# Attention gates: a first tile made ahead, output gates by tanh inside the loop, constants moved into waits

### What does this kernel compute?

```python
# B, H, S, D = 4, 8, 768, 40; per step t:
m_new = np.maximum(f_gate[:, :, t] + m, i_gate[:, :, t])
f_stab = np.exp(f_gate[:, :, t] + m - m_new)
i_stab = np.exp(i_gate[:, :, t] - m_new)
C = f_stab * C + i_stab * np.einsum('bhd,bhe->bhde', vt, kt)
n = f_stab * n + i_stab * kt
denom = np.maximum(np.abs(nq), 1.0)                 # nq = n . q
o = 1.0 / (1.0 + np.exp(-o_gate[:, :, t]))
y[:, :, t] = o * (C @ qt) / denom
# then: moe(x = y) with capacity-limited routing, then moe2 with softmax routing
```

### Which lines change?

The output gates are loaded by the sync queue, one batch and tile at a time, behind the loads of q, k and v. Their sigmoid becomes `0.5 * tanh(x / 2) + 0.5`, two ScalarE passes of 320 columns, done in the loop in every second step. Columns, parts and transposes of the gates are made for the first 128 positions before the loop (`spans[0]`), and for the other 640 in its steps -2 to 0; the parts are cast by ScalarE and no longer by GpSimd, the columns are made by VectorE and no longer by GpSimd. Clearing `qD` is shared between GpSimd and ScalarE, `C` and `xs` are cleared by VectorE. The constants of the routing are made after the loop. TensorE gets matmuls on constants whose results nobody reads (`busy`): 9 and 4 before the loop, 4 in step -1, 8 and 3 around the last transposes.

```diff
--- before.py
+++ after.py
@@ -95,8 +95,6 @@
     V, d = nc.vector, dve.drain
     dve.wait_ge(sh.lists_made, 6 + NE)
     V.tensor_tensor(sh.code_t[:, :], sh.ident[:, 0:NE], sh.pow4[:, :], ALU.mult)
-    for g in range(2):
-        V.tensor_scalar(sh.prefix[:, g, NT:], sh.slot_col[:, 0:1].to_broadcast([P, 2]), 0.5, None, ALU.mult)
     d()
     V.tensor_reduce(sh.code_p[:, :], sh.code_t[:, :], AX.X, ALU.add)
     d()
@@ -105,6 +103,13 @@
     V.scalar_tensor_tensor(sh.code_p[:, :], sh.code_p[:, :], 0.0, sh.code_p[:, :], ALU.is_equal, ALU.add)
 
 
+def routing_ends(nc, act, sh):
+
+    act.wait_ge(sh.lists_made, 6 + NE)
+    for g in range(2):
+        nc.scalar.activation(sh.prefix[:, g, NT:], sh.slot_col[:, 0:1].to_broadcast([P, 2]), ACT.Copy, scale=0.5)
+
+
 def attention(nc, a, sh):
 
     with ExitStack() as ctx:
@@ -113,11 +118,13 @@
         X = sb("X", [P, NT + 1, DM])
 
         bands = [slice(i * BH, (i + 1) * BH) for i in range(3)]
+        upto = [slice(0, (3 - i) * BH) for i in range(3)]
         gate = sb("gate", [3 * BH, 2, S])
         ig, fg = gate[:, 0, :], gate[:, 1, :]
         m, lf, G, col, rm = (sb(x, [3 * BH, S]) for x in ("m", "lf", "G", "col", "rm"))
         rest = [sb(f"rest{i}", [3 * BH, S]) for i in range(2)]
-        G_parts, part = sb("G_parts", [3 * BH, S], BF), sb("part", [3 * BH, S], BF)
+        spans = [slice(0, P), slice(P, S)]
+        G_parts = sb("G_parts", [3 * BH, S], BF)
         pick_row = sb("pick_row", [3 * BH, BH], BF)
         mask = sb("mask", [P, P])
         eG, colT = sb("eG", [P, NC * BH]), sb("colT", [P, NC * BH])
@@ -135,14 +142,17 @@
         den, rden, scaled = sb("den", [P, HU]), sb("rden", [P, QB, HU]), sb("scaled", [P, 2, HU, D])
         xs = sb("xs", [P, B, DM])
         xT = sb("xT", [P, 3, P])
-        p_G, p_S, p_O, p_L = bank[1:3], bank[3:5], bank[5:7], bank[7]
+        p_T, p_G, p_S, p_O, p_L = bank[0], bank[1:3], bank[3:5], bank[5:7], bank[7]
         halves = [slice(PW * j, PW * j + D) for j in range(2)]
 
-        in_gate, in_wg, consts, m_done, G_done, rest_done, col_done, parts_done, gates_T, colT_done, eG_done, pg, dg = (
-            sem(x) for x in ("in_gate", "in_wg", "consts", "m_done", "G_done", "rest_done", "col_done", "parts_done", "gates_T",
-                             "colT_done", "eG_done", "pg", "dg"))
+        in_gate, in_wg, consts, pg, dg, gate_half = (sem(x) for x in ("in_gate", "in_wg", "consts", "pg", "dg", "gate_half"))
+        lf_zero, act_carry = sem("lf_zero"), sem("act_carry")
+        half_zeroed = sem("half_zeroed")
+        m_done, sum_done, lf_done, G_done, part_done, rest_done, col_half, col_done, gates_T, colT_done, eG_done, rm_done = (
+            sem(x) for x in ("m_done", "sum_done", "lf_done", "G_done", "part_done", "rest_done", "col_half", "col_done", "gates_T",
+                             "colT_done", "eG_done", "rm_done"))
         in_qk, in_v = ([sem(f"in_{n}{b}") for b in range(B)] for n in ("qk", "v"))
-        in_o = [sem(f"in_o{c}") for c in range(NC)]
+        in_o = [sem(f"in_o{b}") for b in range(B)]
         gate_o, zeroed = sem("gate_o"), sem("zeroed")
         G_psum, S_psum, O_psum, xT_psum, L_psum = pe_sems = [
             sem(x) for x in ("G_psum", "S_psum", "O_psum", "xT_psum", "L_psum")]
@@ -156,9 +166,13 @@
 
         block = ctx.enter_context(nc.Block())
 
-
         @block.sync
         def _(sp):
+            def gate_load(c, b):
+
+                sp.dma_start(X[:, bass.ds(c * B + b + 1, 1), :].rearrange("p i n -> p (i n)"),
+                             a["o_gate"][bass.ds(c * P, P), b * DM:(b + 1) * DM]).then_inc(in_o[b], 16)
+
             def tile_load(c, b, first):
                 if not first:
 
@@ -187,12 +201,19 @@
                 sp.sem_inc(x, 32)
             sp.dma_start(gate[:, :, :].rearrange("p g t -> p (g t)"), a["gates"]).then_inc(in_gate, 16)
             tile_load(0, 0, True)
+            tile_load(0, 1, True)
+            gate_load(0, 0)
             sp.dma_start(wg[:, :, :, :].rearrange("p g j e -> p (g j e)"), a["w_gates"]).then_inc(in_wg, 16)
-            for b in range(1, B):
+            for b in range(2, B):
                 tile_load(0, b, True)
+                gate_load(0, b - 1)
+            gate_load(0, B - 1)
             with sp.Fori(1, NC) as c:
                 for b in range(B):
                     tile_load(c, b, False)
+
+                    sp.wait_ge(gate_o, c * B - B + b + 1)
+                    gate_load(c, b)
                     keep_x(c - 1, b)
             for b in range(B):
                 keep_x(NC - 1, b)
@@ -206,33 +227,14 @@
             nc.gpsimd.memset(rm[:, :], 1.0).then_inc(pg, 1)
             nc.gpsimd.memset(mask[:, :], 0.0).then_inc(pg, 1)
             pool.wait_ge(pg, 2)
-
-            nc.gpsimd.memset(rm[:, :].rearrange("p (c t) -> p c t", t=P)[:, :, 0:1], 0.0).then_inc(consts, 1)
-            pool.wait_ge(consts, 1)
-            for j in range(2):
-                nc.gpsimd.memset(qD[PW * (1 - j):PW * (2 - j), :, :, j, :], 0.0).then_inc(zeroed, 1)
-                pool.wait_ge(zeroed, j + 1)
-            nc.gpsimd.memset(C[:, :, :, :], 0.0).then_inc(consts, 1)
-            nc.gpsimd.memset(v[:, :, :, D:V1], 1.0).then_inc(consts, 1)
-            nc.gpsimd.memset(xs[:, B - 1, :], 0.0).then_inc(consts, 1)
-
+            nc.gpsimd.memset(rm[:, :].rearrange("p (c t) -> p c t", t=P)[:, :, 0:1], 0.0).then_inc(rm_done, 1)
             nc.gpsimd.affine_select(out=mask[:, :], in_=mask[:, :], pattern=[[1, P]], compare_op=ALU.is_ge,
                                     fill=NEG, base=0, channel_multiplier=-1).then_inc(pg, 1)
+            pool.wait_ge(rm_done, 1)
             pool.wait_ge(pg, 3)
-            routing_constants(nc, sh)
-            pool.wait_ge(m_done, 1)
-            nc.gpsimd.tensor_tensor(col[:, :], ig, m[:, :], ALU.subtract).then_inc(pg, 1)
-            pool.wait_ge(G_done, 1)
-            pool.wait_ge(pg, 4)
-            nc.gpsimd.tensor_tensor(col[:, :], col[:, :], G[:, :], ALU.subtract).then_inc(col_done, 1)
-            pool.wait_ge(col_done, 1)
-            for i, band in enumerate(bands):
-                if i:
-                    pool.wait_ge(rest_done, i)
-                    pool.wait_ge(parts_done, i)
-                nc.gpsimd.tensor_copy(G_parts[band, :], (G, *rest)[i][band, :]).then_inc(parts_done, 1)
-            pool.wait_ge(parts_done, 3)
-            pool.wait_ge(colT_done, 1)
+            nc.gpsimd.memset(qD[PW:, :, :, 0, :], 0.0).then_inc(zeroed, 1)
+            pool.wait_ge(zeroed, 1)
+            nc.gpsimd.memset(v[:, :, :, D:V1], 1.0).then_inc(consts, 1)
 
             def col_mask(c, k):
 
@@ -248,7 +250,7 @@
                 b, h0 = k // 2, k % 2 * HU
                 wait_done(pool, W_done, u)
                 pool.wait_ge(in_v[b], c * 16 + 16)
-                pool.wait_ge(consts, 4)
+                pool.wait_ge(consts, 3)
                 wait_done(pool, O_psum, u - QB)
                 nc.gpsimd.tensor_tensor(wv[:, k % QB, :, :], v[:, b, h0:h0 + HU, :],
                                         W[:, k % QB, :, P - 1:P].to_broadcast([P, HU, V1]), ALU.mult).then_inc(wv_done, 1)
@@ -267,6 +269,7 @@
                 wait_done(pool, rd_done, u)
                 nc.gpsimd.tensor_tensor(scaled[:, par, :, :], num[:, k % QB, :, 0:D],
                                         rden[:, k % QB, :].unsqueeze(2).to_broadcast([P, HU, D]), ALU.mult).then_inc(scaled_done, 1)
+                pool.wait_ge(gate_o, c * B + b + 1)
                 pool.wait_ge(X_in[b], 32 * c + 32)
                 wait_done(pool, xT_psum, c * B + b - B)
                 wait_done(pool, scaled_done, u)
@@ -275,6 +278,8 @@
                                         ALU.mult).then_inc(y_done, 1)
 
             def step(c, k, last):
+                if k == UPC - 3:
+                    pool.wait_ge(colT_done, 2)
                 if not (last and k + 3 >= UPC):
                     col_mask(c, k + 3)
                 if not (last and k + 2 >= UPC):
@@ -284,9 +289,10 @@
                 if k >= 0:
                     finished(c, k)
 
+            pool.wait_ge(colT_done, 1)
             col_mask(0, 0)
-            pool.wait_ge(gate_o, NT)
             steps(pool, step)
+            routing_constants(nc, sh)
 
         @block.scalar
         def _(act):
@@ -309,25 +315,57 @@
                 nc.scalar.activation(xT[:, 0:2, :].rearrange("p j t -> p (j t)"), p_L[:, 0:2 * P], ACT.Copy).then_inc(xT_done, 1)
                 nc.scalar.activation(xT[0:KT[2][1], 2, :], p_L[0:KT[2][1], 2 * P:3 * P], ACT.Copy).then_inc(xT_done, 1)
 
+            def gate_columns(n):
+
+                width = (BH, (NC - 1) * BH)[n]
+                act.wait_ge(gates_T, n + 1)
+                nc.scalar.activation(colT[:, n * BH:n * BH + width], p_T[:, n * BH:n * BH + width], ACT.Copy).then_inc(colT_done, 1)
+                nc.scalar.activation(eG[:, n * BH:n * BH + width], p_T[:, (NC + n) * BH:(NC + n) * BH + width], ACT.Exp).then_inc(eG_done, 1)
+
```

(150 more changed lines are left out.)

### What does the profiler show before the change?

One profiled execution on the slowest core, in us unless ns is written; L12 is line 12 of the kernel. 1 busy time (PEld: TensorE's weight loads), 2 busy tenths in 40 slices (PEclk: granted clock), 3 DMA queues, 4 the chain that ended last, 5 costly groups with the idle time before them and its releaser, 6 DMA issues. The chain is left out here.

```text
span 810.2 us, 16421 instructions
## 1 busy us (share of the span) xinstructions
PE 707.8 (87%) x4855; PEld 627.9 (78%) x4855; DVE 549.8 (68%) x1666; ACT 294.2 (36%) x743; POOL 341.0 (42%) x484
## 2 busy tenths in 40 slices
PE   0799999999435799888899999987999999999996
PEld 0699999999324695776777887873989899899996
DVE  5569899998677777777888756464536366455652
ACT  4322222222013442241635446451524255344440
POOL 7568887787003322140615326342324134240441
PEclk9999999999557999999999999999999999999998
DMA  8956667761642423231343352344653335451610
GB/s 274 176 155 187 190 184 188 194 187 38 206 124 65 158 80 95 79 119 62 79 136 120 103 173 88 134 145 159 221 157 117 119 108 165 148 164 57 201 35 19
DMA packets 99639, 109.56 MB, mean 135 GB/s; under 512 B 39053, under 2 KB 83726, under 8 KB 99568
## 3 DMA queue, kind: packets, MB, share of 16 engines
q1 hardware_dynamic: 88384, 84.27, 36.2%
q0 software_dynamic: 4080, 12.61, 4.8%
q10 hardware_dynamic: 7104, 11.80, 4.4%
HBM read 89.45 MB, written 20.02 MB: 135 GB/s over the span
## 5 line engine op out<-in xcount | busy, mean ns | idle before, releaser
L566 POOL TENSOR_TENSOR parts_w2l<-all_w,parts_w2h 128x320 fp32r<-128x320 f32 x128 | 111.8, 898 | 275.6 <-ACT parts_w2h L553 275.2
L640 DVE SCALAR_TENSOR_TENSOR l_hl<-bank,l_hh 128x384 fp32r<-128x384 f32 (+1 forms) x138 | 78.0, 566 | 93.4 <-ACT l_hh L636 92.0
L636 ACT ACTIVATE l_hh<-bank 128x384 fp32r<-128x384 f32 (+1 forms) x138 | 69.0, 500 | 132.6 <-PE bank L607 127.9
L603 PE MATMUL bank<-l_xh,parts_w1h 128*128 128x384 f32 x256 | 89.5, 350 | 11.2 <-DVE l_hl L640 9.8
L604 PE MATMUL bank<-l_xl,parts_w1h 128*128 128x384 f32 x256 | 86.3, 337 | 0.0
L605 PE MATMUL bank<-l_xh,parts_w1l 128*128 128x384 f32 x256 | 86.3, 337 | 0.0
L560 DVE TENSOR_TENSOR parts_w1l<-all_w,parts_w1h 128x384 fp32r<-128x384 f32 x128 | 77.6, 638 | 1.1 <-ACT parts_w1h L546 0.7
L627 PE MATMUL bank<-parts_w2h,l_hh 128*128 128x320 f32 x232 | 75.1, 324 | 0.7 <-DVE l_hl L640 0.5
L628 PE MATMUL bank<-parts_w2l,l_hh 128*128 128x320 f32 x232 | 72.3, 312 | 0.0
L629 PE MATMUL bank<-parts_w2h,l_hl 128*128 128x320 f32 x232 | 72.3, 312 | 0.0
L1434 PE MATMUL bank<-parts_w2h,l_hh 128*128 128x320 f32 x192 | 67.5, 351 | 3.5 <-issue 1.9
(11 more groups left out here) (269 smaller groups left out, 1728.9 us busy)
## 6 DMA issues: line engine op xcount, KB each, us to landing
all_w<-in_moe_w SPq DMA_DIRECT2D x16, 1024.0 KB, 5.4
all_w<-in_moe_w SPq DMA_DIRECT2D x10, 1280.0 KB
all_w<-in_moe_w SPq DMA_DIRECT2D x32, 256.0 KB, 6.4
all_w<-in_moe_w ACTq DMA_DIRECT2D x6, 1280.0 KB
att_kT<-in_kT SPq DMA_DIRECT2D x24, 256.0 KB, 2.8
att_qD<-in_qT SPq DMA_DIRECT2D x48, 128.0 KB, 3.1
att_qT<-in_qT SPq DMA_DIRECT2D x24, 256.0 KB, 3.2
rows<-parts_pad SPq DMA_DIRECT2D x8, 483.0 KB, 7.1
```

Source lines behind the costliest of these rows:

```text
L566: ops.tensor_tensor(sh.w2l[:, r, p, :], sh.w2[:, p, :], sh.w2h[:, r, p, :].bitcast(FP), ALU.subtract).then_inc(sh.w2_low, 1)
L603: T.matmul(dst, sh.w1h[:, r, k, f], xh[:, k, :], start=k == 0, stop=False)
L636: return nc.scalar.activation(hh, src, ACT.Relu)
L640: return nc.vector.scalar_tensor_tensor(hl, src, 0.0, hh.bitcast(FP), ALU.max, ALU.subtract)
```

### How fast was the old version?

| | |
|---|---|
| Time, median of 3 executions | 804.6 us (804.33 to 815.23) |
| Profiled execution, its own time | 811.87 us |
| Span of the profiled execution | 810.2 us |
| TensorE (PE) busy | 707.8 us, 87% |
| VectorE (DVE) busy | 549.8 us, 68% |
| ScalarE (ACT) busy | 294.2 us, 36% |
| GpSimd (POOL) busy | 341.0 us, 42% |

### What was predicted before the run?

The prediction took a serial chain to bound the loop's start and TensorE, busy 41.8 of 42 us, the loop. Terms: 804.6 - 7.5 - 8 + 0.5 = 789.6; it predicted 789.5 us, 8 in 10 between 783 and 800.

### Faster or slower?

New time over old: 0.9879, so faster.

The kernel after takes 794.12 us in the median of 12 executions (792.42 to 804.76); the kernel before, timed beside it, 802.37 us (800.32 to 815.23, 12 executions). The ratio is 0.9879 with a 95% interval of 0.9846 to 0.9912: faster by 1.2%. The time lies in the forecast range of 783 to 800 us, but the gain is 8.3 us by the medians (9.7 by the ratio) and not the 15.1 that the sum gave. The ratio leaves out the executions that lie more than 1.5% above the fastest of their kernel: the one at 815.23 us before, the three at 804.31 to 804.76 after.

The account below looks back on a forecast made before the run.

Parts of the forecast that it names:

- the sum: Whole kernel: 804.6 us less 7.5 for the start, less 8 for TensorE's speed, plus 0.5 charged, giving 789.6.
- The start: Ahead of the attention loop: first matmul 9 us earlier, near 16 us; 1.5 us exposed in the first two steps, net 7.5.
- TensorE's slow start: Between 25 and 48 us: 118 matmuls at 5.1 per us, later 9.4; slow start costs 10.5 us, 8 counted as gain.
- Output gates in the loop: ScalarE in the attention loop: moved gates cost about 0.9 us every second step, with slack; 0.5 us charged in all.
- The end: After the attention loop: the routing constants hide behind the last transposes; no separate size given.
- The strongest counter-case: Attention loop: gate passes delay exponentials each second step (21 us) and the clock stays slow, giving 818 us.

### Why was the prediction right in direction and held in its range, and where it missed?

The main cause of the gain is the earlier start of the attention loop. Its first matmul comes at 14.98 us in place of 24.92, 9.94 us earlier, and its first outputs at 21.33 in place of 29.30, 8.0 us earlier; the end of the attention moves from 199.78 to 191.36, 8.4 us, when a typical execution of the kernel before (803.43 us) is compared with one of the kernel after (794.18 us). The medians give 8.3 us. The earlier start comes from an earlier gate load, from VectorE passes that no longer run beside GpSimd's, and from making only 128 of the 768 columns ahead of the loop; it is kept because constant matmuls bring TensorE to its full rate by the start of the loop, as in the profiled execution, or soon behind it.

The time fell into the forecast range, and within 2% as held the likeliest, but partly by luck: the forecast took 8 us from a term that was worth about 1, and it counted from a median of 804.6 us (3 executions) where 12 executions gave 802.4. From 802.4 the forecast gain of 15.1 would have led to 787.3, 6.8 us below what was measured.

**The start: right in its net, with two misses that cancel by chance.** The prediction put the first matmul 9 us earlier and gave 1.5 us back for the work on the other 640 columns, net 7.5. Measured: 9.94 us, and 2.58 given back (from the first matmul to the first outputs 6.35 us, against 3.77 in the kernel before with constant matmuls ahead of its loop), net 7.4. What is given back was 1.1 us more than forecast, and the first matmul 0.9 us earlier. The 9.94 are 1.8 us for a gate load that lands at 7.49 and not at 9.29, 1.5 for a subtraction that takes 0.95 and not 2.44 us, and 6.6 between the end of the scan for G and the first matmul (8.6 before, 2.0 after). The landing varies: 8.94 to 9.29 us in three traces with the old load order, 7.33 to 8.09 in five with the new one, 1.5 us apart in the mean. With only the split of the gate work undone (all 768 columns made ahead of the loop again) the kernel took 797.8 us, 3.7 more than after; in that trace constant matmuls at the lower rate held the loop for about 2.3 us, so the share of the split lies between 1.4 (from the medians) and 3.0 us (from the first outputs), an estimate. That the gate load came earlier because the output gates no longer load beside it was read from the traces and not tried by itself.

**TensorE's slow start: the term that was mis-sized.** The prediction counted 8 us, from 118 matmuls in 23 us in the profile of before against 9.4 per us later. The row was read rightly, and the mechanism is there, but that profile was of an execution that took 811.87 us where the median was 804.6: its first four groups of products of q and k took 2.02 us each, which is half the rate (1.08 at full rate). A second profile of the same kernel had the rate rise about 19 us sooner, 205 matmuls in the same 23 us, and an attention shorter by 8.99 us. Only 7 of 66 executions of the kernel before took 810 us or more. With constant matmuls alone put into the kernel before, its loop ran at the full rate from its first step and the median fell by 0.8 us (ratio 0.9995, 0.9974 to 1.0015, so the 0.8 does not stand clear of noise). So the term was about 0.8 us and not 8, and 15.1 us of forecast gain less 7.2 are 7.9, near the 8.3 measured. The Trainium skill, "TensorE: Matmul & The Clock Gate", part 1 on the clock gate, says of the warm-up that "it's run-variable"; these two executions agree. The same passage holds the ramp to be under 1% of a typical span; here it changed one by 8.99 of 810 us, 1.1%, and the measurement decides.

**A coupling that the sum did not have.** The constant matmuls and the early start are not two terms to be added. In the kernel before, the constant matmuls bring 0.8 us. Taken out of the kernel after, the median rises by 6.1 us, to 800.2 (3.9 by the means), and even its fastest execution has three groups of products at half rate. The traces suggest why: without constant matmuls the full rate came near 28.5 us in one trace with a loop that starts at 15.59 us and in one with a loop that starts at 24.92, so the earlier loop had about 9 us more at half rate. The sizes are rough, as the intervals are wide (0.9909 to 0.9998 of the kernel before without the constant matmuls, 0.9846 to 0.9912 with them), and these are two traces of executions that differ among themselves.

**Output gates in the loop: right.** The prediction said that two passes of about 0.46 us every second step have slack, and charged 0.5 us for them; nothing of that is seen. With that work doubled the attention ended at 191.33 us against 191.36, and the median was 794.8 against 794.1. From the first outputs to the scaled result of the last unit (the last four heads of the last tile) the attention takes 165.6 us before (29.30 to 194.91) and after (21.33 to 186.92).

**The end: small.** The prediction said that the routing constants, now made after the loop, hide behind the last transposes. From the last unit's result to the routing 4.87 us before and 4.44 after. The last transposes and logits run at the full rate (0.55 and 0.93 us for what took 0.90 and 1.54), which would be 0.96 us; about half of it goes into a longer wait just ahead of the routing (0.93 us in place of 0.40), whose cause stays open. Neither the constant matmuls at the end nor the moved routing constants were tried by themselves.

The strongest counter-case, in which the gate passes delay every second step and TensorE stays slow at the start (818 us), fell on both of its conditions.

Left open: some executions of the kernel after are near 804.5 us (3 of 12). With 31 constant matmuls in place of 9 ahead of the gate transposes none of 10 was above 800.1, but three were at 799 to 800, and the median did not fall (794.9). None of these was caught by a profile, but the mean granted clock of each execution is on record: 0.940 to 0.942 in the three near 804.5, 0.948 to 0.958 in the other nine; 0.945 to 0.946 in the three at 799 to 800, 0.952 to 0.957 in the other seven. From 0.954 to 0.941 over 803 us, at 0.50 in place of 1.00, comes about 21 us more at the lower level, an estimate. The first profile of the kernel before had about 19 us more at half rate than the second and lost 8.99 us, so a rate that falls again or comes late in the loop would fit; where in the execution it lies is not shown.

### What carries over to other kernels?

Compare the own time of a profiled execution with the median before a row is priced: 811.87 against 804.6 said that some 7 us of that trace were not in the median, and a stretch at half the matmul rate was the first place to look for them. When a loop is made to start earlier, ask whether TensorE has been at work ahead of it: an earlier start and constant matmuls in the wait are to be priced together. Work that is split off and moved to a loop's first steps is paid where it stands in front of the first result, on the engine that feeds it: here passes on VectorE, 2.6 of 9.9 us.

### What did the runs show of the hardware?

- The same kernel held TensorE at half rate until about 48 us in one execution and until about 28 us in another, at the same start of its loop (24.92) and with 100% busy shares in both. The busy share of TensorE says nothing of this; the duration of one group does (2.02 against 1.08 us). The granted clock in the rows was 1.00 in both stretches, so there that column did not show which of its two levels (1.2 or 2.4 GHz) the engine had either.
- A VectorE pass of 96x768 stretched by 1.5 us when it ran beside a GpSimd pass of 2.4 to 2.6 us over the same width, whichever pass it was: the second subtraction took 2.44 us and not 0.95 in two traces of the kernel before, and where the GpSimd pass came 0.77 us later the subtraction took 0.95 us and the scan behind it 3.25 and not 1.75.
- The nine constant matmuls behind the first scan and the four behind the first transposes brought the full rate by 13.99 us in one trace (four 128x512 matmuls in 1.04 us). With the gate passes doubled, which changes nothing ahead of the loop, the same four took 1.89 us and the rate rose only in the first products of q and k.
- With all 768 gate columns made ahead of the loop, a pause of 1.92 us in TensorE was followed by a granted clock of 0.50, 1.2 GHz, and twelve 128x512 matmuls of 432 ns each; the four ahead of the pause had taken 1.04 us together. Constant matmuls put in a wait can so cost time themselves: here about 2.3 us.
